# Other token blocks, a split weight load and one more early row block in the second half of a fused attention and two-MoE kernel

## The edit

The pairs were one of blocks of 512 tokens and four of 448; they become three of 512 and two of 384. The sum stays 2304, so there are still five pairs, 40 groups, 1680 passes of `block` and 36 row blocks of each half's kind. The eight tiles of `wf` for the two halves were loaded four at a time behind the ring's loads of a half's first group; now two go behind the first group's and two behind the second's. A third row block is begun (its first three of four steps) ahead of the end of the last group's products. VectorE gets a loop for the low part of the seventh y operand where a pair has only six row blocks.

```diff
-    BLOCKS = [NT] + [448] * 4
+    BLOCKS = [NT] * 3 + [384] * 2
...
-            def load_wf(half):
-                for f in range(4):
+            def load_wf(half, fs):
+                for f in fs:
                     sp.dma_start(wf[:, f].bitcast(F32), wfs_dram[half % 2 * 4 + f]).then_inc(wf_in, DMA)
...
                         for n in (2 * group + RING, 2 * group + RING + 1):
                             if n < 2 * GROUPS:
                                 load_ring(n)
-                        if f == 0:
-                            if 2 * pair + half > 0:
-                                sp.wait_ge(rows_done, rows_before(2 * pair + half))
-                            load_wf(half)
+                        if f == 0 and 2 * pair + half > 0:
+                            sp.wait_ge(rows_done, rows_before(2 * pair + half))
+                        if f < 2:
+                            load_wf(half, (2 * f, 2 * f + 1))
...
                     rows(half, 1, range(3))
+                    rows(half, 2, range(3))
                     for i in range(c):
-                        rows(half, i, [3] if i < 2 else range(4))
+                        rows(half, i, [3] if i < 3 else range(4))
...
                         add_rows(half, i)
                         if i < 7 and pair + 1 < len(BLOCKS):
                             low_of_y(pair + 1, i)
+                    if pair + 1 < len(BLOCKS):
+                        for i in range(len(row_blocks(BLOCKS[pair])), 7):
+                            low_of_y(pair + 1, i)
```

## The computation

```python
def reference(q, k, v, moe_w_in, moe_w_out, w1, w2, w3, w_out2):      # q, k, v: (8, 8, 576, 64)
    k_p, v_p = k and v averaged over groups of 8 keys                 # 72 keys are left
    attn = softmax(q @ k_p.T / 8) @ v_p
    x = attn.transpose(0, 2, 1, 3).reshape(4608, 512)
    h = x @ w_in                                                      # 512 x 2048
    y = maximum(0.01 * h, h) @ w_out                                  # 2048 x 512
    a, b = y @ w1, y @ w2                                             # 512 x 1024 each
    return ((a * b) @ w3) @ w_out2                                    # 1024 x 1024, 1024 x 512
```

## The kernel as it stood

| | |
|---|---|
| median of 3 runs | 1519.81 us (1519.68 to 1520.23) |
| the profiled execution's own time, its span | 1522.09 us, 1520.4 us |
| TensorE matmul busy | 1503.0 us, 99% of the span, 7564 matmuls |
| VectorE, ScalarE, GpSimd busy | 60%, 29%, 18% |
| granted clock of TensorE | 1.0 |
| share of the chain that ended last: TensorE | 91% |

### Profiler output for the unedited kernel

The page is one execution under the profiler, slowest core; times in us unless marked ns, Lnnn a source line. Parts: engine busy times, 40 slices in busy tenths (PEclk is TensorE's granted clock), DMA queues, the critical chain, the costliest instruction groups (busy, mean ns, idle before and its releaser), DMA issues.

```text
span 1520.4 us, 20752 instructions
## 1 busy us (share of the span) xinstructions
PE 1503.0 (99%) x7564; PEld 1238.9 (81%) x7564; DVE 910.5 (60%) x1351; ACT 443.3 (29%) x816; POOL 270.0 (18%) x290
## 2 busy tenths in 40 slices
PE   7999999999999999999999999999999999999999
PEld 6677778787777777777788888888889888888887
DVE  5777888887878888878752233433533525525423
ACT  4322322322323223223222223322222323223221
POOL 5867044152310110200000020001002020020000
PEclk9999999999999999999999999999999999999999
DMA  8754343345232423331111021464375456547532
GB/s 242 224 146 144 93 149 127 109 133 149 92 109 60 132 71 112 105 104 59 40 36 56 0 84 49 168 230 178 135 290 200 186 209 238 212 150 276 217 126 100
DMA packets 101533, 210.57 MB, mean 138 GB/s; under 512 B 45152, under 2 KB 49248, under 8 KB 101472
## 3 DMA queue, kind: packets, MB, share of 16 engines
q1 hardware_dynamic: 93024, 176.18, 34.3%
q0 software_dynamic: 8448, 33.56, 6.5%
HBM read 161.48 MB, written 48.23 MB: 138 GB/s over the span
## 4 chain that ended last, share of the span: by engine, by line
PE 91%; DVE 5%; issue 2%; ACT 1%; DMA 0%; POOL 0%; SPq 0%; DVEq 0%; ACTq 0%
PE ps L606 49%; PE ps L759 23%; PE ps L780 13%; PE ps L662 2%; PE ps L634 2%; DVE att L1125 1%; PE ps L621 1%; DVE att L1087 1%; DVE ps L1156 1%; ACT fr L862 1%; DVE ps L1097 1%; DVE att L1089 1%; DMA io<-in_moe_w_out 0%; PE ps L647 0%; DVE att L1074 0%
## 5 line engine op out<-in xcount | busy, mean ns | idle before, releaser
L606 PE MATMUL ps<-fr 128*128 128x512 f32 x3648 | 863.2, 394 | 1.7 <-DVE fr L1165 0.9
L606 PEld LDWEIGHTS ps<-fr 128*128 128x128 f32 x3648 | 676.9, 188 | 158.6 <-issue 13.7
L759 PE MATMUL ps<-fr 128*128 128x448 f32 (+1 forms) x1680 | 353.2, 370 | 1.7 <-issue 1.5
L759 PEld LDWEIGHTS ps<-fr 128*128 128x128 f32 x1680 | 315.1, 188 | 37.2 <-issue 3.1
L780 PE MATMUL ps<-fr 128*128 128x512 f32 x864 | 199.4, 389 | 0.0
L780 PEld LDWEIGHTS ps<-fr 128*128 128x128 f32 x864 | 162.2, 188 | 33.2
L1156 DVE TENSOR_TENSOR ps<-g,ps 128x512 f32<-128x512 f32 x144 | 99.8, 693 | 133.7 <-ACT g L862 132.2
L862 ACT ACTIVATE att<-ps 128x448 f32<-128x448 f32 (+3 forms) x222 | 98.9, 462 | 256.9 <-PE ps L759 133.0
L862 ACT ACTIVATE g<-ps 128x512 f32<-128x512 f32 x152 | 90.7, 596 | 280.3 <-PE ps L606 280.3
L862 ACT ACTIVATE fr<-ps 128x512 fp32r<-128x512 f32 (+1 forms) x168 | 97.3, 586 | 189.3 <-DVE ps L1156 176.4
L1151 DVE TENSOR_TENSOR fr<-ps,fr 128x512 fp32r<-128x512 f32 x144 | 99.4, 690 | 85.6 <-ACT fr L862 85.6
(11 more groups left out here) (70 smaller groups left out, 847.3 us busy)
## 6 DMA issues: line engine op xcount, KB each, us to landing
fr<-w_w_sums_scratch SPq DMA_DIRECT2D x80, 896.0 KB, 6.1
fr<-w_w_out_split_scratch SPq DMA_DIRECT2D x40, 512.0 KB, 8.5
w_w_sums_scratch<-fr POOLq DMA_DIRECT2D x16, 896.0 KB, 4.1
att<-in_k SPq DMA_DIRECT2D x32, 288.0 KB
att<-in_q SPq DMA_DIRECT2D x64, 144.0 KB, 3.7
att<-in_v SPq DMA_DIRECT2D x32, 288.0 KB
y_scratch<-io SPq DMA_DIRECT2D x36, 256.0 KB, 2.2
io<-x_scratch SPq DMA_DIRECT2D x8, 1024.0 KB, 5.4
```

What stands on the lines that cost most here:

```text
L606: last = pe.matmul(dst, s_, m_, start=start and j == 0 and e == 0, stop=stop and j == len(terms) - 1 and e == 2)
L759: done = pe.matmul(dst, st, mv, start=i < 3 and j == 0 and e == 0, stop=j == 1 and e == 2, skip_group_check=True)
```

## On the chip

Run time stayed within half a per cent, up by 0.16%.

The changed kernel took 1522.74 us (median of 22 runs, 1520.34 to 1526.17), the kernel before, on the same chip, 1520.44 us (22 runs). The ratio is 1.0016, with a 95% interval of 1.001 to 1.0021: slower by 0.16%, a small loss that is clear of noise.

The account below looks back on a forecast made before the run. TensorE's nearly unbroken matmuls were taken to bound the second half, so only pass spacing and gaps counted. Spacing gave nothing and gaps 1.7 us: 1519.8 - 1.7 = 1518.1, say 1518 us, range 1513.5 to 1534 us.

Parts of the forecast that it names:

- a little may come back: Ring loads in pairs of 384: due about 5.4 us after issue against 6.1 us median landing; no size given.
- the line through 512 and 448 columns: Second-half block products: 178.7 ns per pass at 384 columns, so 348.6 us before and after, nothing won or lost.
- the better case: Second-half passes of 384 columns cheaper than the line, down to 173 ns, giving 1514.5 us; chance of faster 0.33.
- The 1.7 us of gaps before: Three gaps 20 products into a half (0.83, 0.15, 0.71 us): halving the folded-matrix portion should remove most of 1.7 us.
- the third early row block: Row block begun early: covers a wait that the chain does not show, so gives nothing.
- The rival: Second-half passes: 188 ns weight load sets spacing, 384 columns take 202.7 ns, 16.1 us lost, 1534 us; chance of slower 0.31.
- The median landing of 6.1 us: Ring loads in pairs of 384: median landing of 6.1 us, set against a load due about 5.4 us after issue.

## Looking back

### Why the prediction missed

The forecast was 1518 us, a little faster; the kernel took 1522.74 us against 1520.44, slower by 2.3 us. That lies in the stated range of 1513.5 to 1534 us, but the sign was wrong.

- **Main cause of the outcome: gaps in front of ring loads in the pairs of 384.** The weights of a half's fourth group are loaded behind the second group and needed five products later. With 384 columns a group lasts 42 x 173.5 ns = 7.3 us and the load is due after 5.2 us. Behind each of the first two groups of a half, 2 x 896 KB of ring and 2 x 512 KB of the folded matrix (the half of w3 @ w_out2 that the row blocks need) are queued, 2.88 MB, which at the 400 GB/s of a full queue takes 7.2 us: as long as the group (at 448 columns a group lasts 42 x 202.7 ns = 8.5 us, and with the same split no gap is left). The second group's loads therefore find the first group's just leaving: the load that TensorE needs landed 6.0, 6.8, 5.2 and 6.9 us after its issue, and the trace shows gaps of 0.89, 1.69, 0.16 and 1.81 us. With the folded matrix issued ahead, at the start of a half, where the DMA engines had been idle, and nothing else changed, the load lands after 4.4 to 4.5 us, the gaps vanish and the kernel takes 1515.68 us. In the timed runs the gaps and what follows from them thus cost 1522.74 - 1515.68 = 7.1 us. What is not explained is the size of each gap: in all four halves the last folded tile ahead of the load landed 2.0 us after the load's issue, and still the four landings differ by 1.7 us.
- **The step that failed** was the sentence that in the pairs of 384 "a little may come back", for which the sum had no term. The prediction had the mechanism, the place and the deadline, 5.4 us against a median landing of 6.1; these two alone give 0.7 us in each of four halves, 2.8 us, more than the 1.7 us that it took off. The cost was 7.1 us. Bytes queued per group over the rate of a full queue, 7.2 us against a group of 7.3 us, would have shown that the queue has no slack there, though not how long the gaps get.
- **The gain that the prediction left out of its sum.** It took 178.7 ns for a pass of 384 from the line through 512 and 448 columns, and so put nothing for the new sizes. The passes took 173.5 ns, and 672 x (178.7 - 173.5) ns = 3.5 us; with the folded matrix early in both, the new sizes took 3.48 us less than the old. The prediction had named this as the better case, down to 173 ns.
- **The 1.7 us of gaps before** went as forecast: with the old sizes and only the split and the third early row block the kernel took 1518.63 us, 1.75 us less, with no gap.
- **The rival, that the 188 ns weight load sets the spacing and the time is 1534 us**, fell. At 384 columns the passes follow each other in 173.5 ns, less than one load's record.
- **The third early row block** was said to give nothing. It was not run by itself; the 1.75 us above are used up by the 1.69 us of gaps.

The median landing of 6.1 us was also the wrong figure to hold against the deadline. In the kernel before, the ring's 80 loads landed between 4.4 and 9.3 us after their issue, and how late the one that TensorE waits for lands is set by what is queued ahead of it (4.4 to 4.5 us with nothing ahead, 5.2 to 6.9 us in the changed kernel):

```profile
DMA to landing us min/median/max: 4.4/6.1/9.3
```

The sum by measured terms: -1.75 us (old gaps) - 3.5 us (passes) + 7.1 us (new gaps and what follows) = +1.9 us, against +2.3 us measured. Of the 7.1 us the trace of the changed kernel shows 4.55 us of gaps and 4 x 0.25 us of slower passes behind them. The remaining 1.5 us are open: the profiled execution, 1520.70 us, was 2.0 us faster than the median of its kernel, and that of the kernel without gaps only 0.5 us.

A fall of the clock behind a gap, which cost 1.56 us in the trace of the kernel with all four folded tiles put back behind a half's first group, explains a part of it at most: the 13 of the 22 runs of the changed kernel whose mean clock is 1.0 still have a median of 1522.13 us. The other nine have a mean clock of 0.997 to 0.999, which does not say where the clock fell: 3 of 24 runs of the kernel before had it too, and with the old sizes and the folded matrix at the start of a half a trace shows the fall in the first half of the launch. Longer gaps in other executions would fit, since one execution alone has gaps from 0.16 to 1.81 us, but no second trace of the changed kernel shows them.

### What to carry to other kernels

A tile size that makes the arithmetic faster also shortens the time in which the next weights must arrive: for each step, set the bytes queued ahead of a load over the measured rate against the step's own length, and do it for the smallest tile. Where the two are equal, as here, expect waits. Judge a load's deadline by the landing of that load, not by the median of all loads of its kind. Look for the stretch in which the DMA engines stand idle and move the loads that are not urgent there (here the start of a half); this was worth 7 us with the new sizes, where splitting the burst over two steps was not enough. A gain in pass time that is bought with gaps may be lost twice: once here the clock fell behind a gap of 1.81 us, for another 1.56 us.

### What the hardware showed that was not expected

- The spacing of passes with 128 x 128 fp32 weights was 226.7 ns at 512 columns, 202.7 at 448 and 173.5 at 384. From 384 to 512 columns that is 53.2 ns for 128 columns, 0.416 ns each, or one clock of 2.4 GHz. At that price the columns alone take 213.3, 186.7 and 160.0 ns, which leaves 13.4, 16.0 and 13.5 ns. The 448 pass is the odd one, so a line through 512 and 448 misled; why 448 pays more is open.
- The records of weight loads overlap each other. In the stretches of 384 TensorE's weight load is busy all the time (7.00 of 7.00 us), and each record is 188 ns long at a spacing of 173.5 ns. The Trainium skill ("Perfetto Trace Analysis", section "Identifying the Most-Contended Engine") recommends the busy share of weight loads, beside the share of the peak rate that the matmuls reach, as a measure of how near TensorE is to its limit. Here the busy share reached 100% while the spacing still followed the columns, so it did not show a limit of the loads.
- The full queue moved 396 to 430 GB/s from HBM. The Trainium skill ("DMA: Bandwidth & Descriptors", "Specifications") gives about 358 GB/s as the HBM limit of a core and 435 as that of the fabric. These stretches, of 2 to 5 us, lie above the first and under the second, with one core at work; one stretch of 2 us of the kernel before has 438 GB/s.
- In one trace a gap of 1.81 us was followed by some 3 us at 1.2 GHz, and three others of 1.74 to 1.90 us were not.
